# A fused attention and MLP kernel: weight loads one per head, a copy moved behind an exponential, and another order in the last tile's products

## The diff under test

The four loads of weight tiles that SyncE issued together at the end of its round n = 10 are issued one in each of the rounds 10 to 13, ahead of the parts of q and k. ACT's copy of the turned maxima comes after the exponential of the head's sixth tile, where it was before it. The last hidden tile starts with the four matmuls of the high part for the first two accumulators, ahead of the wait for the low part. The similarities are computed as before.

```diff
-                if n == NH - 6:
-                    for j in range(GROUP):
-                        load_w(0, j, j)
+                if NH - 6 <= n < NH - 6 + GROUP:       # now ahead of place_q, place_k, load_qk
+                    load_w(0, n - NH + 6, n - NH + 6)
...
-                    elif q == 2 and n + 2 < NH:
-                        exps(g + 1, extra=lambda: tops_copy(n + 2))
                     else:
                         exps(g + 1)
+                    if q == 2 and n + 2 < NH:
+                        tops_copy(n + 2)
...
             def second_product(layer, t, j, start, stop, free=None, final=False):
                 pe.wait_ge(hid_hi_ready, t + 1)
+                if final:
+                    for o in range(2):
+                        for w in (w_out_hi, w_out_lo):
+                            pe.matmul(acc_ps[o], hid_hi[:, j % 2, o * P:(o + 1) * P], w[:, j], start=False, stop=False,
+                                      skip_group_check=True)
                 pe.wait_ge(hid_lo_ready, t + 1)
...
+                        if final and o < 2 and m < 2:
+                            continue
```

## The computation

```python
B, H, S, D = 2, 8, 768, 64          # 16 heads in all
q_assign = argmax(normalized(q) . normalized(centroids))     # 16 clusters, same for k
scores = where(q_assign == k_assign, q @ k.T / sqrt(D), -1e9)
x = softmax(scores) @ v                                      # 1536 tokens x 512
h = x @ w_in1;  x = softplus(h) @ w_out1                     # 512 -> 2048 -> 512
h = x @ w_in2;  y = (h * clip(h + 3, 0, 6) / 6) @ w_out2
```

## Baseline

| | |
|---|---|
| median time | 779.09 us (776.96 to 781.44, 3 runs) |
| the profiled execution | 779.18 us, span 777.4 us |
| PE busy | 767.1 us, 99% of the span |
| ACT, DVE, POOL busy | 333.0, 458.9 and 396.9 us |
| DMA engines, 155 to 170 us | share 0.72, 171 GB/s |
| all of PE's waits that have a releaser, 30 to 330 us | 3.3 us, of it 2.0 us in one wait for the one-hot rows of `ka` |

### Its profile

How to read it: one execution, slowest core, us unless ns; L and a number is a source line. 1 busy time by engine, 2 the same in 40 slices (tenths; PEclk the granted TensorE clock), 3 DMA queues, 4 the chain that set the end, 5 groups by cost and what they waited for, 6 DMA issues and landing times.

```text
span 777.4 us, 12564 instructions
## 1 busy us (share of the span) xinstructions
PE 767.1 (99%) x3950; PEld 652.9 (84%) x3950; DVE 458.9 (59%) x822; ACT 333.0 (43%) x621; POOL 396.9 (51%) x324
## 2 busy tenths in 40 slices
PE   8999999998999999999999999999999999999998
PEld 7899999998988878888888888888888888888886
DVE  5889989987986564454444644464444453444443
ACT  4788788886886433443333443331111211121112
POOL 5448657657765364444445354454444545444451
PEclk8999999999999999999999999999999999999999
DMA  8478677678651523232332223233232432324211
GB/s 223 112 175 190 145 186 187 151 181 254 151 136 24 163 82 109 83 107 85 105 97 92 106 83 108 85 106 109 81 108 89 155 105 84 108 83 162 87 48 55
DMA packets 52907, 93.25 MB, mean 120 GB/s; under 512 B 9632, under 2 KB 16000, under 8 KB 52864
## 3 DMA queue, kind: packets, MB, share of 16 engines
q1 hardware_dynamic: 52608, 92.12, 41.5%
q10 hardware_dynamic: 256, 0.59, 0.3%
HBM read 64.42 MB, written 4.67 MB: 89 GB/s over the span
## 4 chain that ended last, share of the span: by engine, by line
PE 75%; SPq 1%; issue 1%; DMA 1%; ACT 1%; DVE 0%; POOL 0%; ACTq 0%; POOLq 0%
PE pt_ps L1003 25%; PE s_ps L984 11%; PE s_ps L985 11%; PE s_ps L986 11%; PE o_ps L1003 8%; PE o_ps L971 3%; PE pt_ps L951 3%; PE s_ps L937 1%; PE s_ps L939 1%; DMA oh_dram<-oh_rows 1%; PE s_ps L907 0%; SPq L321 0%; ACT probs L606 0%; DMA ka<-oh_dram 0%; SPq L320 0%
## 5 line engine op out<-in xcount | busy, mean ns | idle before, releaser
L557 POOL TENSOR_TENSOR w_in_lo<-w_in_raw,w_in_hi 128x512 fp32r<-128x512 f32 x92 | 118.7, 1291 | 278.1 <-DVE w_out_hi L801 278.1
L984 PE MATMUL s_ps<-x_hi,w_in_hi 128*128 128x512 f32 (+1 forms) x384 | 149.8, 390 | 0.8 <-POOL w_out_lo L558 0.5
L985 PE MATMUL s_ps<-x_lo,w_in_hi 128*128 128x512 f32 (+1 forms) x384 | 149.4, 389 | 0.0
L986 PE MATMUL s_ps<-x_hi,w_in_lo 128*128 128x512 f32 (+1 forms) x384 | 149.4, 389 | 0.0
L671 ACT ACTIVATE act_b<-s_ps,three 128x512 f32<-128x512 f32 x48 | 33.1, 690 | 214.4 <-PE s_ps L986 214.4
L558 POOL TENSOR_TENSOR w_out_lo<-w_out_raw,w_out_hi 128x512 fp32r<-128x512 f32 x92 | 119.0, 1293 | 0.0
L854 DVE SCALAR_TENSOR_TENSOR hid_f<-act_b,s_ps 128x512 f32<-128x512 f32 x48 | 33.1, 689 | 134.0 <-ACT act_b L671 134.0
L785 DVE TENSOR_TENSOR p_lo<-pt_ps,p_hi 128x512 fp32r<-128x512 f32 x144 | 98.3, 686 | 22.3 <-ACT p_hi L615 19.1
L852 DVE SCALAR_TENSOR_TENSOR hid_f<-s_ps,act_b 128x512 f32<-128x512 f32 x48 | 33.2, 692 | 126.8 <-ACT act_b L666 126.8
L615 ACT ACTIVATE p_hi<-pt_ps 128x512 fp32r<-128x512 f32 x144 | 85.8, 597 | 35.9 <-PE pt_ps L951 35.9
L779 DVE TENSOR_REDUCE neg_max<-s_ps 128x1 f32<-128x768 f32 x96 | 91.2, 950 | 7.6 <-PE s_ps L939 6.2
(11 more groups left out here) (127 smaller groups left out, 1386.0 us busy)
## 6 DMA issues: line engine op xcount, KB each, us to landing
w_in_raw<-in_w_in SPq DMA_DIRECT2D x96, 256.0 KB, 2.6
w_out_raw<-in_w_out SPq DMA_DIRECT2D x96, 256.0 KB, 2.8
qk_raw<-in_qk SPq DMA_DIRECT2D x16, 384.0 KB, 3.6
v_raw<-in_v SPq DMA_DIRECT2D x16, 192.0 KB, 3.9
qa<-qk_hi SPq DMA_DIRECT2D x16, 192.0 KB, 3.3
qb<-qk_hi SPq DMA_DIRECT2D x16, 192.0 KB, 3.5
inv_all<-inv_dram SPq DMA_DIRECT2D x16, 192.0 KB, 3.6
o_low<-o_sb SPq DMA_DIRECT2D x16, 192.0 KB, 2.9
```

What stands on the lines that cost most here:

```text
L557: pool.tensor_tensor(w_in_lo[:, s], w_in_raw[:, s], w_in_hi[:, s].bitcast(f32), ALU.subtract).then_inc(wl_ready, 1)
L984: pe.matmul(h_ps[j], w_in_hi[:, j, d], hi, start=d == 0, stop=False)
L985: pe.matmul(h_ps[j], w_in_hi[:, j, d], lo, start=False, stop=False)
L986: last = pe.matmul(h_ps[j], w_in_lo[:, j, d], hi, start=False, stop=d == DT - 1)
```

## A guess before measuring

PE, busy in 99% of the span, was taken to bound the kernel. 779.1 - 3.75 - 0.2 = 775.2 us, plus 0.2 for a short remaining wait, gave 775.4 us, between 773.4 and 778.4.

## On the chip

The edit saved 0.52% of the run time.

The kernel with the change takes 775.74 us in the median (774.62 to 776.64, 6 runs) against 779.05 us before (776.96 to 781.44, 6 runs). The ratio on record is 0.9948 with a 95% interval of 0.9933 to 0.9963; the quotient of the two medians, 0.9958, lies in that interval. The change makes the kernel faster by 0.4 to 0.5 per cent, 3.31 us in the medians. The time forecast was 775.4 us.

A forecast was written before the change was run, and what follows sets the result against it.

The forecast's parts named there:

- The size of this term: Attention, gap at head 12: wait and lower clock after the four weight loads issued together; removing them gives -3.75 us.
- The forecast for the clock alone: Stretch after PE's wait at head 12: granted clock 0.89 on average, costing about 1.4 us more.
- Why the burst made PE wait: SyncE's queue: loads fill the DMA engines and hold up head 12's one-hot store until 181.50; PE then waits 2.01 us.
- the DMA share from 170 to 185 us: Attention with one 512 KB load per head: 1.9 us of DMA work per 14.2 us head, share about 0.85.
- Whether one load per head would bring new waits: Attention, spread loads: 0.2 us added to the forecast time for a short remaining wait.
- a rival of two full gaps: Heads 12 and 13: early loads delay one-hot rows, 2 x 3.75 us lost, about 782.7 us; chance of slower 0.05.
- The copy behind the exponential: ACT in attention: moves 0.4 us of work while PE is busy throughout; 0, at best -0.2 us.
- The last tile: Last hidden tile: PE no longer stands still for the low part; last accumulator finished 0.2 us earlier, -0.2 us.

## Afterwards

### Why the prediction was right, and which steps were off

**The main cause.** Before the change, eight loads of 256 KB went out together, ahead of the store of the one-hot rows that head 12's scores need. The store was held up mostly by the 2 MB ahead of it, PE waited 2.01 us for these rows, and then it worked at a lower granted clock, which cost 1.6 to 1.8 us more. With one tile per head the wait and the low clock are gone. Spreading the loads alone gave 777.09 us against 779.49 (ratio 0.9971, 0.9957 to 0.9985); the whole change with the loads put back together gave 779.00 against 779.49 (1.000, 0.9983 to 1.0018). In the trace the heads 10 to 15 became 3.83 us shorter, and the span 3.2 us.

**The size of this term** was forecast as 3.75 us, from the distance of two stores. The traces come near it: without their waits for the one-hot rows, the heads 10 to 15 take 83.6 us in the two traces with a fallen clock and 81.8 to 82.0 us in the four without. So the clock cost 1.6 to 1.8 us, beside a wait of 2.01, together 3.6 to 3.8 us. The windows of the low clock give the same: 2 us each at 0.72, 0.50 and 0.93 lose 1.7 us. The forecast for the clock alone, 1.4 us from its mean of 0.89, was a little low. The measured times agree less well. Spreading the loads alone gave 2.40 us in the medians, or 1.2 to 3.4 us by the interval, and 3.75 lies above that.

**Why the burst made PE wait** was the step that was put wrongly. The prediction named the full DMA engines, but its chain was that the loads hold up the one-hot store until it is issued at 181.50, and it counted with the time of issue. With the same 2 MB in two transfers the store went out just 1.2 us behind the first of them, yet it took 8.8 us to land, and PE waited 2.45 us. With eight issues of an eighth of the bytes the store went out late, at 182.01, landed in 1.85 us, and PE waited 0.62 us. So it is mostly the bytes ahead of the small store, and only in small part SyncE's time to issue. The forecast came out all the same, because one tile per head removes both: the DMA share from 170 to 185 us went from 1.00 to 0.79 (the forecast said 0.85). That the total did not depend on which of the two it was is luck.

**Whether one load per head would bring new waits** was given 0.2 us and a rival of two full gaps. Heads 12 and 13 had no wait in the trace after, and the rival did not come true. But the margin is thin: the reads of head 12 were issued by 184.6 us and PE reached the scores at 187.54, and with the loads spread alone PE waited 0.48 us at head 14.

**The copy behind the exponential** was forecast as nothing, or 0.2 us at best. With the same loads, a kernel with the moved copy is shorter in the heads 10 to 15 by 0.38 us (loads together) and 0.60 us (loads spread), of which 0.35 and 0.48 us are shorter waits for the one-hot rows. What is left is 0.03 and 0.12 us. All of these are differences of single traces, which wander by up to 0.97 us over a stretch of equal work. The medians leave room for more than nothing: the whole change gained 3.31 us and the loads spread alone 2.40 us. The intervals of the two overlap, and with the loads together the moved copy and the last tile's order gained nothing that shows (ratio 1.000, 0.9983 to 1.0018). So whether the moved copy shortens the waits once the loads are spread stays open.

**The last tile** was forecast as 0.2 us. PE did gain: the last accumulator's copy starts 3.15 us after the last matmul of the tile before, instead of 3.48. But from that matmul to the end it is 6.48 us and was 6.51. The three other traces with the old order show 6.45 to 6.53 us, and the other one with the new order shows 6.48. The reason that fits is in the stores: four of 256 KB, the first of them issued 4.46 us before the end with the old order and 4.29 us with the new one. Once they flow, the DMA engines are full (share 1.00 and 389 GB/s, 1.04 and 397), here in one window of 1 us, before (774 to 775 us) and after (772 to 773 us):

```profile
774.00:775.00 1.00, 0.33 (x2) 0.00 (x0) 0.00 (x0) 0.88 (x2) 0.00 (x0) 1.00 1.00 389
```

```profile
772.00:773.00 1.00, 0.00 (x0) 0.00 (x0) 0.00 (x0) 0.00 (x0) 0.00 (x0) 1.00 1.04 397
```

The copy of the first accumulator, which lets the stores start, comes 0.13 us later (1.56 us after that matmul instead of 1.43). The term was mis-sized: it measured 0.03 us. That the stores set the end is read from these traces and was not tested by a run of its own.

**The time.** 779.1 less 3.75 and 0.2, with 0.2 added, gave 775.4 us; 775.74 was measured. The difference of 0.3 us is smaller than the spread of either kernel's runs. That it is so small is in part luck: the loads alone gained less in the medians than their 3.75 us, the last tile gave nothing, and the rest of the 3.31 us is not assigned to a cause.

### What to carry to other kernels

A large prefetch that has no deadline should not go out all at once ahead of a small transfer that has one. Here what counted was mostly the bytes in front of it and not the number of issues, so that merging the loads did not help (two of 1 MB made PE wait 2.45 us, eight of 256 KB made it wait 2.01), while 512 KB per head, still ahead of the small transfer, left no such wait in the kernel after and one of 0.48 us with the loads spread alone. A gap on PE of 2 us may cost nearly as much again in clock (1.6 to 1.8 us here), and no list of waits shows that part. Where the last stores fill the DMA engines, look at when the first of them can start before the last matmul is moved: here the last accumulator's copy came 0.33 us earlier and the end 0.03 us.

### What the runs showed of the hardware

The loss of clock did not follow the length of the gap. PE's clock fell to 0.50 behind a wait of 1.66 us and behind one of 2.01 us, and stayed at 1.00 behind one of 2.45 us, each of them in one trace. The windows of the kernel before:

```profile
187.00:189.00 2.00, 0.32 (x1) 0.30 (x2) 0.45 (x1) 0.87 (x2) 0.89 (x2) 1.00 0.34 115
189.00:191.00 2.00, 2.00 (x11) 1.84 (x10) 0.96 (x1) 0.00 (x0) 1.92 (x2) 0.72 0.98 241
191.00:193.00 2.00, 2.00 (x9) 1.82 (x8) 0.69 (x1) 1.88 (x4) 0.50 (x1) 0.50 1.01 223
193.00:195.00 2.00, 2.00 (x17) 1.95 (x15) 1.54 (x3) 0.93 (x3) 0.00 (x0) 0.93 1.01 227
```

The Trainium skill, "TensorE: Matmul & The Clock Gate", section "Part 1: The HAM clock gate (the "warmup" mystery)", states that the chip's activity window is free-running, so that the moment of a change depends on where in it the work falls. The three gaps do not contradict that, but three are too few to show it, and it stays open whether another cause decides.

A mean clock of 1.000 is not always a full clock. In the run with the loads spread alone, the record of the granted clock says 1.00 from the start, while the first two matmuls of a tile's scores took 0.99 us at 15.10 to 24.27 us and 0.59 us at 27.58 us. The kernel before, whose record has windows at 0.50, takes 0.59 us for the same two where its clock is 1.00 and 0.99 us where it is 0.50 (191.80 us). The durations of equal matmuls are the check.
